# First expert tile of a routed mixture: gathered half from memory, half by one-hot matmuls, and run by itself

## The edit

- Tile 0 is put together in two ways. The rows of it that come from blocks 0 to 5 are scattered and read back from `routed` as before (a slot not yet filled holds a row of zeros). Blocks 6 to 11 are not waited for: VectorE compares a row of numbers 0 to 127 with each token's slot, which gives a one-hot matrix `pick` for each block, and TensorE multiplies it with the high half of `y` (made by ScalarE) and the low half (made by VectorE). The twelve products add up in one PSUM bank, and VectorE adds the bank to the rows read.
- GpSimd's scatters of blocks 6 to 11 wait until tile 0 has been read.
- Tile 0 goes through alone: `first_mm1`, `turn_h(0)`, `mm2(0)`, and only then `mm1(1)`. The products for the segment tables stand within `first_mm1`. ScalarE makes the high halves of tile 0's x and h and of tile 1's x. Two filling matmuls (`dense(2)`) go ahead of `first_mm1`.
- In later tiles `mm1` does the low halves of the weights last, and waits for them only there.
- The reciprocals of the gate (`gate(c)`) are taken out of `choose(c)`, the last one is put behind the assembly of tile 0; the last piece of low halves of expert 0 comes after the tables, and so does the last load of weights of expert 4.

```diff
 (SyncE)
+            sp.wait_ge(g_done, NSTEP * M4)
+            sp.dma_start(iota[:, :], consts[:, C_IOTA:C_IOTA + P]).then_inc(s_iota, 16)
+            for x, c in ((0, 0), (0, 1), (1, 0)):
+                load_weights(sp, x, 1, c, STREAM)
...
+            sp.wait_ge(s_route, 16 * FIRST_PICK)
+            sp.dma_start(xg[0][:, :], routed[0:P, 0:DM]).then_inc(s_x0, 16)
+            load_weights(sp, 1, 1, 1, STREAM)
+            sp.wait_ge(rows_done, 1)
             sp.wait_ge(s_route, 16 * NJ)
-            rows_in(0)
-            sp.wait_ge(rows_done, 1)
             for t in range(1, NSLOT_TILES):
                 rows_in(t)
 (GpSimd)
                 for j in range(CT * c, CT * (c + 1)):
+                    if j == FIRST_PICK:
+                        pool.wait_ge(s_x0, 16)
                     pool.indirect_dma_start(out=routed, out_offset=bass.IndirectOffsetOnAxis(ap=slot[:, j:j + 1].bitcast(U32), axis=0),
 (ScalarE)
+            def y_high_of(j):
+
+                act.wait_ge(y_added, CT * (NSTEP - NCHUNKS) + j + 1)
+                if j == FIRST_PICK:
+                    act.wait_ge(gl_done, NSTEP * M4)
+                act.activation(split_y(y_hi, j), y[:, j, 0:DM], ACT.Copy).then_inc(y_high, 1)
...
             act.wait_ge(y_ready, 3 * NSTEP)
-            for x in range(2):
-                weights_hi(x, 1, RING_STEP, range(8))
+            weights_hi(0, 1, RING_STEP, range(8))
+            x_hi(0)
+            weights_hi(1, 1, RING_STEP, range(4))
+            act.wait_ge(s_route, 16 * NJ)
+            h_hi(0, 0)
+            h_hi(0, 1)
+            x_hi(1)
+            weights_hi(1, 1, RING_STEP, range(4, 8))
             act.wait_ge(table_done, 1)
 (VectorE)
+                if CT * c >= FIRST_PICK:
+                    for j in range(CT * c, CT * (c + 1)):
+                        dve.tensor_scalar(pick[:, j - FIRST_PICK, :], iota[:, :], slotf[:, j:j + 1], None, ALU.is_equal).then_inc(pick_done, 1)
...
+            def y_low_of(j):
+
+                dve.wait_ge(y_high, j - FIRST_PICK + 1)
+                dve.tensor_tensor(split_y(y_lo, j), y[:, j, 0:DM], split_y(y_hi, j).bitcast(F32), ALU.subtract).then_inc(y_low, 1)
...
+            dve.wait_ge(picked_x, 1)
+            dve.wait_ge(s_x0, 16)
+            dve.tensor_tensor(xg[0][:, :], ps[:, PICK_BANK, :], xg[0][:, :], ALU.add).then_inc(x0_added, 1)
+            gate(3)
...
-            x_in(0)
-            for t in range(NSLOT_TILES):
+            relu(0)
+            dve.wait_ge(s_route, 16 * NJ)
+            h_in(0)
+            x_in(1)
+            for t in range(1, NSLOT_TILES):
                 relu(t)
                 if t + 1 < NSLOT_TILES:
                     x_in(t + 1)
-                if t >= 1:
-                    y_out(t - 1)
+                y_out(t - 1)
                 h_in(t)
 (TensorE)
+            def gather(j):
+
+                pe.wait_ge(pick_done, j - FIRST_PICK + 1)
+                pe.wait_ge(y_low, j - FIRST_PICK + 1)
+                mask = pick[:, j - FIRST_PICK, :]
+                pe.matmul(ps[:, PICK_BANK, :], mask, split_y(y_hi, j), start=(j == FIRST_PICK), stop=False)
+                mm = pe.matmul(ps[:, PICK_BANK, :], mask, split_y(y_lo, j), start=False, stop=(j == NJ - 1))
+                if j == NJ - 1:
+                    mm.then_inc(picked_x, 1)
+
+            def dense(n):
+
+                some = split_piece(S_W1H, 0, 0)
+                for i in range(n):
+                    pe.matmul(ps[:, 4, :], some[:, 0:P], some, start=True, stop=True)
...
             logit(11)
+            pe.wait_ge(e_lo[0], 8)
+            gather(6)
+            gather(7)
             ranks(3)
             pe.wait_ge(scum_done, NJ)
             pe.wait_ge(slot_done, 4)
             pe.matmul(ps[:, 3, 12 * E:13 * E], cst[:, C_ONE:C_ONE + P], scum[:, NJ, :], start=True, stop=True).then_inc(total_ready, 1)
+            for j in range(8, NJ):
+                gather(j)
...
+            def first_mm1():
+
+                pe.wait_ge(xt_hi, 1)
+                for kt in range(KD):
+                    pe.matmul(ps[:, 0, :], xth[:, kt, :], weights(S_W1H, 0, kt), start=(kt == 0), stop=False)
+                    pe.matmul(ps[:, 0, :], xth[:, kt, :], weights(S_W1L, 0, kt), start=False, stop=False)
+                    if kt == 1:
+                        segments_2()
+                segments_3()
+                pe.wait_ge(xt_done, 1)
+                for kt in range(KD):
+                    mm = pe.matmul(ps[:, 0, :], xtl[:, kt, :], weights(S_W1H, 0, kt), start=False, stop=(kt == KD - 1))
+                mm.then_inc(mm1_done, 1)
+                for kt in range(KD):
+                    k = KD + kt
+                    pe.matmul(ps[:, 1, :], xth[:, kt, :], weights(S_W1H, 0, k), start=(kt == 0), stop=False)
+                    pe.matmul(ps[:, 1, :], xtl[:, kt, :], weights(S_W1H, 0, k), start=False, stop=False)
+                    mm = pe.matmul(ps[:, 1, :], xth[:, kt, :], weights(S_W1L, 0, k), start=False, stop=(kt == KD - 1))
+                    if kt == 1:
+                        segments_4()
+                mm.then_inc(mm1_done, 1)
+
             def mm1(t):
 
-                pe.wait_ge(e_lo[0], needs[t])
+                pe.wait_ge(e_hi[0], needs[t])
                 pe.wait_ge(xt_done, t + 1)
...
-                        mm = pe.matmul(ps[:, c, :], xth[:, kt, :], weights(S_W1L, t, k), start=False, stop=(kt == KD - 1))
+                pe.wait_ge(e_lo[0], needs[t])
+                for c in range(2):
+                    for kt in range(KD):
+                        mm = pe.matmul(ps[:, c, :], xth[:, kt, :], weights(S_W1L, t, KD * c + kt), start=False, stop=(kt == KD - 1))
                     mm.then_inc(mm1_done, 1)
...
                 for kt in range(KF):
                     if t == 0:
                         pe.wait_ge(e_lo[1], kt + 1)
+                        if kt == KF // 2:
+                            turn_x(1)
+                            pe.wait_ge(ht_done, 2)
...
             turn_x(0)
-            mm1(0)
-            turn_x(1)
+            dense(2)
+            first_mm1()
             turn_h(0)
+            mm2(0)
             pe.wait_ge(table_done, 1)
             for t in range(1, NSLOT_TILES):
                 mm1(t)
                 if t + 1 < NSLOT_TILES:
                     turn_x(t + 1)
-                mm2(t - 1)
+                if t >= 2:
+                    mm2(t - 1)
                 turn_h(t)
```

More of the change, by code:

```diff
@@ L66 @@
 G_END = G_AHEAD + 4 * NSEG
+C_IOTA = C_SEG + G_END
 def constants():
-    c = np.zeros((P, C_SEG + G_END), np.float32)
+    c = np.zeros((P, C_IOTA + P), np.float32)
+    c[:, C_IOTA:C_IOTA + P] = np.arange(P)
     c[:, C_BLANK + DM + 1:C_BLANK + ROW].view(np.int32)[:, :] = NO_TOKEN
@@ L85, in constants @@
         c[0, C_BASE + e] = NTOK * e
-    seg = c[0:NSEG, C_SEG:]
+    seg = c[0:NSEG, C_SEG:C_IOTA]
     expert, run = np.arange(NSEG) // NRUN, np.arange(NSEG) % NRUN
@@ L115, in build @@
     ctx = ExitStack()
+    M4 = QF // P
     with ctx:
@@ L225, in build @@
             x += [put(f"{name}_{i}", [P, HALF], F32) for i in range(1, TEMPS)]
+        put = Map(shared)
+        y_hi = [[], put("y_hi1", [P, CT, DM], F32R)]
+        put.at = shared + 2 * M4 * HALF * 4
+        y_lo = [[], put("y_lo1", [P, CT, DM], F32R)]
+        put.at = shared + 4 * M4 * HALF * 4
+        y_hi[0] = put("y_hi0", [P, CT, DM], F32R)
+        assert put.at <= late
+        put = Map(yt_at + 2 * KD * P * 4)
+        y_lo[0] = put("y_lo0", [P, CT, DM], F32R)
+        temps = put.at
         put = Map(yt_at)
@@ L253, in build @@
         chosen = put("chosen", [P, E], F32)
+        iota = put("iota", [P, P], F32)
+        pick = put("pick", [P, 2 * CT, P], F32R)
         put = Map(csel_at)
@@ L268, in build @@
         xth, xtl = [put(x, [P, KD, P], F32R) for x in ("xth", "xtl")]
+        hs = put("hs", [P, F], F32)
         hth, htl = [put(x, [P, KF, P], F32R) for x in ("hth", "htl")]
-        hs = put("hs", [P, F], F32)
         gi = put("gi", [P, NSLOT_TILES, 2], F32)
@@ L362, in build @@
         s_route = sem("s_route")
+        s_iota = sem("s_iota")
+        s_x0 = sem("s_x0")
+        y_high = sem("y_high")
+        y_low = sem("y_low")
+        pick_done = sem("pick_done")
+        picked_x = sem("picked_x")
+        x0_added = sem("x0_added")
         s_e = [[sem(f"s_e{x}{c}") for c in range(2)] for x in (1, 2)]
@@ L402, in build @@
         NSTEP = 16
-        M4 = QF // P
         HBANKS = 3
@@ L486, in build, with rows_landed, split_y @@
         FIRST_SEL = (7, 6, 4, 5)
+        FIRST_PICK = NJ - 2 * CT
+        PICK_BANK = 5
+        def rows_landed(t):
+            return 32 * (t // 2 + 1) - (0 if t % 2 else 16)
+        def split_y(part, j):
+            return part[(j - FIRST_PICK) // CT][:, (j - FIRST_PICK) % CT, :]
         LAST_BANKS = (2, 0)
@@ L671, in rows_in @@
                     sp.wait_ge(xt_ready, t - 1)
[L672 to L676, removed]
```

(119 more changed lines are left out.)

7 lines of the change are left out of this document (2 added, 5 removed).

## The program it belongs to

```python
def _moe2_ref(x, w_gate, w1, w2) -> np.ndarray:
    N, D = x.shape
    E = w_gate.shape[1]
    logits = x @ w_gate
    expert_idx = np.argmax(logits, axis=1)
    logits_shift = logits - logits.max(-1, keepdims=True)
    probs = np.exp(logits_shift)
    probs /= probs.sum(-1, keepdims=True) + 1e-09
    gate_w = probs[np.arange(N), expert_idx]
    out = np.zeros((N, D), dtype=np.float32)
    for e in range(E):
        mask = expert_idx == e
        if not mask.any():
            continue
        xe = x[mask]
        h = np.maximum(xe @ w1[e], 0.0)
        ye = h @ w2[e]
        out[mask] = gate_w[mask, None] * ye
    return out.astype(np.float32)
```

## Baseline

| | |
|---|---|
| Time, median of 3 runs | 808.94 us (807.91 to 809.73) |
| Profiled execution: time, span | 807.04 us, 805.1 us |
| Mean granted clock of TensorE | 0.989 of full speed |
| PE busy | 776.0 us (96% of the span) |
| DVE, ACT, POOL busy | 561.1, 492.6, 456.5 us |
| Share of the chain that ended last | PE 88%, ACT 5%, issue 3%, DVE 2%, DMA 2% |

### One profiled run, no edit

The page is one execution under the profiler, slowest core; times in us unless marked ns, Lnnn a source line. Parts: engine busy times, 40 slices in busy tenths (PEclk is TensorE's granted clock), DMA queues, the critical chain, the costliest instruction groups (busy, mean ns, idle before and its releaser), DMA issues.

```text
span 805.1 us, 13401 instructions
## 1 busy us (share of the span) xinstructions
PE 776.0 (96%) x4291; PEld 688.0 (85%) x4291; DVE 561.1 (70%) x964; ACT 492.6 (61%) x978; POOL 456.5 (57%) x405
## 2 busy tenths in 40 slices
PE   8899999999999999999999999994999999999997
PEld 6799899899998999999999999894788888888886
DVE  5788888888887888877788777975454454444541
ACT  5677888878898988778778877944223224222100
POOL 3425265265166787467547645526895659854810
PEclk9999999999999999999999999996999999999999
DMA  8898987975941860950791050075761627561200
GB/s 193 174 220 195 207 169 169 209 166 131 210 134 34 274 204 18 349 172 1 246 358 53 1 208 3 1 244 167 231 225 48 239 84 245 170 235 27 68 33 19
DMA packets 71842, 123.43 MB, mean 153 GB/s; under 512 B 33342, under 2 KB 36126, under 8 KB 67680
## 3 DMA queue, kind: packets, MB, share of 16 engines
q1 hardware_dynamic: 64176, 90.71, 42.2%
q10 hardware_dynamic: 5056, 25.56, 9.5%
q0 software_dynamic: 2544, 6.31, 2.1%
HBM read 60.26 MB, written 34.24 MB: 117 GB/s over the span
## 4 chain that ended last, share of the span: by engine, by line
PE 88%; ACT 5%; issue 3%; DVE 2%; DMA 2%; POOL 0%; POOLq 0%; SPq 0%; ACTq 0%; DVEq 0%
PE ps L1439 7%; PE ps L1475 5%; PE ps L1477 5%; PE ps L1476 5%; PE ps L1576 5%; PE ps L1577 5%; PE ps L1575 5%; PE ps L1718 4%; PE ps L1720 4%; PE ps L1719 4%; PE ps L1744 4%; PE ps L1743 4%; PE ps L1742 4%; PE ps L1426 4%; PE ps L1451 4%; PE ps L1427 4%
## 5 line engine op out<-in xcount | busy, mean ns | idle before, releaser
L807 POOL TENSOR_TENSOR split<-wraw,split 128x512 f32 (+1 forms) x112 | 140.3, 1286 | 53.5 <-ACT split L993 50.7
L993 ACT ACTIVATE split<-wraw 128x512 f32 (+1 forms) x128 | 68.8, 617 | 141.2 <-PE ps L1720 65.9
L1149 DVE TENSOR_TENSOR ptl<-ps,pth 128x512 fp32r<-128x512 f32 x144 | 98.9, 687 | 37.1 <-ACT pth L907 35.1
L907 ACT ACTIVATE pth<-ps 128x512 fp32r<-128x512 f32 x144 | 86.6, 601 | 33.0 <-PE ps L1439 32.8
L782 POOL TENSOR_TENSOR hw<-hw,ha 128x384 f32<-128x384 f32 x64 | 65.2, 1020 | 72.4 <-ACT hw L943 72.4
L1129 DVE TENSOR_REDUCE negmax<-ps 128x1 f32<-128x768 f32 x96 | 91.1, 950 | 8.5 <-PE ps L1427 8.5
L898 ACT ACTIVATE pr<-ps,negmax 128x768 f32<-128x768 f32 x96 | 86.8, 904 | 4.2 <-DVE negmax L1129 4.2
L1439 PE MATMUL ps<-cst,pr 128*128 128x128 f32 x576 | 88.0, 273 | 1.2 <-ACT pr L898 1.2
L1475 PE MATMUL ps<-xh,wih 128*128 128x384 f32 x256 | 86.6, 338 | 0.0
L1477 PE MATMUL ps<-xh,wil 128*128 128x384 f32 x256 | 86.3, 337 | 0.0
L1476 PE MATMUL ps<-xl,wih 128*128 128x384 f32 x256 | 85.9, 336 | 0.0
(11 more groups left out here) (216 smaller groups left out, 2013.6 us busy)
## 6 DMA issues: line engine op xcount, KB each, us to landing
routed<-blank SPq DMA_DIRECT2D x33, 771.0 KB, 14.4
wraw<-in_moe_w ACTq DMA_DIRECT2D x24, 1024.0 KB, 5.5
wraw<-in_moe_w SPq DMA_DIRECT2D x8, 1024.0 KB, 5.7
operand<-qk_hi SPq DMA_DIRECT2D x31, 192.0 KB, 4.2
operand<-qk_hi SPq DMA_DIRECT2D x15, 384.0 KB, 4.9
operand<-qk_lo SPq DMA_DIRECT2D x30, 192.0 KB, 4.3
operand<-mask SPq DMA_DIRECT2D x14, 384.0 KB, 5.2
xg<-routed SPq DMA_DIRECT2D x19, 256.0 KB, 2.7
```

The costliest lines, as they stand in the source:

```text
L807: pool.tensor_tensor(split_piece(E_LO[x], ring, k), wraw[:, x, i, :], split_piece(E_HI[x], ring, k).bitcast(F32), ALU.subtract).then_inc(e ...
L1149: dve.tensor_tensor(ptl[:, at:at + CW], ps[:, 4 + c % 2, :], pth[:, at:at + CW].bitcast(F32), ALU.subtract).then_inc(ptl_done, 1)
```

## On the chip

The edit hardly moved the run time (-0.32%).

The changed kernel takes 806.31 us (median of 11 runs, 803.95 to 808.24) against 808.94 us (11 runs, 807.76 to 809.73): a ratio of 0.9968, 95% interval 0.9956 to 0.998, so 2.6 us less.

The account below looks back on a forecast made before the run. TensorE waits for a serial chain before the first expert matmul, then runs gapless. A 6.6 us lead at mm1(1), less a bubble of 1.5 to 2, nets 4.5 to 5 us: 804.3 us expected, between 801.5 and 808.0.

Parts of the forecast that it names:

- a serial chain: 547 to 562 us, ahead of the first expert matmul: slots, twelve scatters, row read of tile 0, transposes, split; TensorE hardly works.
- the start of tile 0: Tile 0 assembled by about 552.7 us, transposes and xth done by about 555, against 561.87 before.
- the lead of 6.6 us at mm1(1): mm1(1) starts near 570.5 us, 1.1 earlier, with mm2(0), 5.5 us, already behind it.
- the last slots: Slots of the last tokens, needed before tile 0 is picked: known at 549.5 us.
- the sum in `xg`: Eight picking matmuls at up to 0.43 us and an addition of 0.69 bring tile 0 to about 552.7 us.
- The transposes: Tile 0's transposes and xth, after its assembly near 552.7 us: done at about 555 us.
- the way to h: After mm1(0), hs, the turn and the split of h, with nothing to hide them: about 2.5 us.
- The clock in the sum: Low clock at tile 0: picking matmuls at up to 0.43 us each, and 1.4 us more on mm1(0).
- the halts for the segment tables: Some halts within mm1(0), given no size of their own; mm1(0) done near 562 us.
- The bubbles: The bubble of the un-overlapped first tile moves to tile 1 and gives back 1.5 to 2 us.
- Weights and scatters: GpSimd: later scatters near 548.5 us, expert 4's low halves near 561, first eight ending near 571, before mm1(1) wants them.
- The way to slower: VectorE's new work and table halts hold tile 0 to about 558; late weights stall several tiles: 811 us; chance slower 0.10.

## Afterwards

### Why the prediction was right in direction and range, and too large in size

The main cause of the 2.6 us: the first expert tile no longer waits for the last scatters and their way through HBM, so that its first product stands at 557.76 us instead of 561.87, and its second half (mm2(0), 5.6 us of TensorE's time) runs while the rows of tile 1 are on their way. Both are needed. With the one-hot assembly kept but mm2(0) put back behind mm1(1) the kernel took 808.97 us (ratio to before 1.0004), and with only the order changed and the rows all read from memory 814.1 us (1.0063); the two together give 0.9968. These three ratios hold the effect of TensorE's clock too. At equal mean clocks putting mm2(0) back still costs 1 to 2 us, and the order alone still costs 3 us. In the two profiled runs, 1.9 us apart in span, the clock isn't the cause: TensorE does about 10.2 us of work at 1.2 GHz in the changed kernel and 7.7 us in the one before. How much of the 2.6 us between the medians goes with the mean clock (a median of 0.990 against 0.987) isn't shown.

- **What bounds the stretch.** The prediction read the stretch from 547 to 562 us as a serial chain with an idle TensorE, and everything ahead of mm1(1) as worth its full time. That holds: from 546 to 562 us TensorE's busy time rose from 5.41 to 15.53 us, and the lead at mm1(2), 1.84 us, is the difference of the spans, 1.9.
- **The term that was mis-sized.** It was the start of tile 0, and with it the lead of 6.6 us at mm1(1). The prediction had mm1(1) at 570.5 us; it came at 574.12, so the lead was 5.6 - 2.55 = 3.05 us. Of the 3.6 us that it was late, 2.5 arose ahead of the last slots, which the prediction took over from the trace before (549.5) and which came at 552.0. 1.1 more arose between them and the sum in `xg` (4.3 us, not 3.2). That is mostly a slip in the prediction's own sum: its prices, eight picking matmuls at 0.43 us and an addition of 0.69, make 4.1 us, but it allowed 3.2. The transposes took 0.8 less than allowed, mm1(0) 0.2 more, the way to h 0.55 more, mm2(0) 0.1 more.
- **Why the slots were late.** In the trace the logits of block 11 end 2.3 us later than before (548.94 against 546.66 us). About 1.6 of this is the clock, an estimate from two traces: it falls at about 545.4 us and not at 547.9, and the sixteen small matmuls of blocks 10 and 11 take 3.27 us up to the next instruction, where eight took 0.81 us at full clock in the kernel with seven filling matmuls. The other 0.65 is mainly the order: the ranks of blocks 6 to 8 (an edit that the list of the change leaves out) now stand ahead of the turn of block 11, with 0.27 us of waiting ahead of them, and block 11 is turned at 544.92 instead of 543.82 us. VectorE adds 0.3 us, because it now makes a low half of `y` (0.69 us) between the last logits and the last slots.
- **What the runs say of it.** They point to the clock more than to the order. Moving the ranks back behind the logits of block 10 won 2.3 us (803.85 us) and raised the median clock from 0.990 to 0.994; at equal mean clocks it won 0.2 to 0.4 us on average (803.31 and 803.90 us against 803.95 us at 0.994, 804.48 and 805.15 us against 804.83 and 805.10 us at 0.993). Seven filling matmuls with the ranks left where they were won as much (803.57 us). With the fillers in and the ranks moved back, the runs whose clock stayed at 0.999 to 1.0 took 803.42 to 803.78 us, no better than the fillers alone at 1.0 (802.54 to 803.27). That the moved ranks cause the early fall is a possible reading of the medians, not shown: three traces whose kernels are the same up to that point have the fall at 545.4, 545.4 and 546.6 us.
- **The clock in the sum.** The prediction put the picking at up to 0.43 us for each of eight matmuls and charged mm1(0) with 1.4 us of low clock. The picking indeed ran at 1.2 GHz; mm1(0) in this trace didn't, as the clock was back near 555.6. That its 7.0 us came out within 0.2 us of the forecast is luck: the halts for the segment tables, to which the prediction gave no number, cost about 1.5 us over the 5.5 us of its 24 matmuls, in place of the 1.4 us of low clock. What was missing was the low clock on the logits. The Trainium skill, "TensorE: Matmul & The Clock Gate", section "What's actually happening", says that the monitor behind the gate runs freely, so that the point of change shifts from run to run; the traces agree that it shifts: in the changed kernel and in the one with mm2(0) put back behind mm1(1), which are the same to the end of mm1(0), the fall is at 545.4 and 546.6 us and the return at 555.6 and 563.6 us. No trace here shows the monitor itself.
- **The bubbles.** The prediction gave back 1.5 to 2 us for tile 1. It was 1.2: mm1(1) to mm1(2) takes 7.95 us, against 12.34 - 5.6 = 6.74 us before (a whole tile less mm2(0)). This term was a little too large, which hid some of the miss.
- **Weights and scatters.** The prediction let GpSimd start the later six scatters near 548.5 us; it started three at 548.74 and the other three only at 557.05, because they wait for reciprocals that VectorE makes behind the assembly of tile 0. It let GpSimd begin with the weights near 561 us; it began at 564.21, as the table was late, and its eighth low half came at about 574.3, just when mm1(1) began. The forecast that TensorE wouldn't wait for them held. The order "low halves last" wasn't needed for it: with the old order the kernel took 806.52 us, ratio 0.9974 against 0.9968.
- **The way to slower** needed tile 0 to be held to 558 and several tiles stalled by weights. The first nearly came about (557.76), the second not at all, and the kernel was still 2.6 us faster.
- **Luck in the range.** The forecast was 804.3 us, a gain of 4.6 us, and 2.6 us came. The mechanism held, and the measured time lies inside 801.5 to 808.0 us. But single runs of the changed kernel spread from 803.95 to 808.24 us with the clock, a spread that the prediction gave no term for, so the hit owes something to the width of the range.
- **The row read.** The Trainium skill, "DMA: Bandwidth & Descriptors", section "Anatomy of one DMA — SWDGE (gpsimd) path", gives a transfer that GpSimd issues about 2.0 us fixed plus its bytes at 436 GB/s; by that formula, an estimate, 256 KB take 2.6 us. In this kernel SyncE issues the read of a tile's 256 KB of rows, and the trace has 2.7 us for it from issue to landing, close to that figure though on another path.

### What to carry to other kernels

When data goes to memory and back only to be reordered, the first tile can be put together on the chip with one-hot products while the rest takes the long way; but it pays only if there is work that fills the wait for the second tile. Before such a chain is summed up, look at which operations will run at the low clock: it doubled the price of the small matmuls ahead of the hole too (sixteen took 3.3 us instead of 1.6). A run that computes nothing more than the kernel, with a few filling matmuls, helps to tell the cost of the clock from that of the order. And where single executions of one program differ by their mean granted clock, compare medians and clocks, and don't size an effect of 2 us by one trace.

### What the runs showed of the hardware

- The granted clock can fall while TensorE is counted as busy: in the changed kernel near 545.4 us, after a stretch of transposes and matmuls of 8 columns, with PE busy 0.86 us and more in each microsecond. With seven matmuls of 512 columns among them the fall came at about 550.7 us in the profiled run, and three of six runs have a mean clock of 1.0.
- The length of the low stretch differs between traces of the same instructions: from 545.4 to 555.6 us in the changed kernel, and from 546.6 to 563.6 us in the one with mm2(0) put back behind mm1(1), which is the same to the end of mm1(0). TensorE was busy throughout in both.
- Time follows the mean clock closely within one program: 803.95 us at 0.994 and 808.24 us at 0.987 for the changed kernel; 803.42 us at 1.0 and 809.56 us at 0.989 for the one with seven filling matmuls and the ranks moved back. Either spread is larger than the effect of the change, 2.6 us.
- Two waits of TensorE around the short turn of h stood ahead of a new stretch at 1.2 GHz in two of the traces: 0.79 and 1.12 us with seven filling matmuls and the ranks moved back (low from about 570.7 to 574.1 us), 0.79 and 2.38 us with the order of tile 0 alone (about 577.4 to 580.8 us). In the trace of the changed kernel waits of 0.78 and 1.12 us had no such effect.
